# A product of 512 x 1024 fused weights and 512 x 768 activations, done as seven half-depth products of sums

### What does this kernel compute?

```python
# x: attention output, 2 x 768 x 512
h = np.maximum(x @ w_in, 0.0)                       # d_ff = 1024
u, v = h[..., :512], h[..., 512:]
v_n = (v - mu) / np.sqrt(var + 1e-06)
v_s = np.einsum('ts,bsd->btd', w_spatial, v_n) + b_spatial[None, :, None]
x = (u * v_s) @ moe_w_out
h = np.maximum(x @ moe2_w_in, 0.0)                  # d_ff = 1024
conv_out = sum(conv_w[k] * hp[:, k:k + S, :] for k in range(3))
out = (h / (1.0 + np.exp(-conv_out))) @ moe2_w_out
```

### What does the change do?

W (A below, used transposed) and g (B) are cut in 2 x 2 blocks: A in halves of depth and of output features, B in halves of depth and of tokens. The four output blocks are made of seven products of blocks or sums of blocks instead of eight (Winograd's form of Strassen's scheme):

S1 = A21 + A22, S2 = S1 - A11, S3 = A11 - A21, S4 = A12 - S2; T1 = B12 - B11, T2 = B22 - T1, T3 = B22 - B12, T4 = B21 - T2 (in the code's own order of indices). Sums are made in fp32 and then split in high and low.

The loop now walks units u = 0..7, each of two feature blocks (q and q + 4). A unit has seven products of six matmuls, in two banks; between them VectorE adds partial results out of PSUM, five adds of 384 columns. ScalarE makes the first tap and the high part of hg, which VectorE made before. The output of a unit is spread in four half `gate_out`s over the next units.

```diff
-            for G in range(B * GC + 2):
-                if G < B * GC:
-                    gate_in(G)
-                if G >= 2:
-                    gate_out(G - 2)
+            for u in range(NU):
+                gate_in(u, "P1")
+                gate_in(u, "P6")
+                if u >= 2:
+                    gate_out(2 * u - 3, 0)
+                gate_in(u, "P2")
+                gate_in(u, "P7")
+                if u >= 2:
+                    gate_out(2 * u - 3, 1)
+                gate_in(u, "P5")
+                gate_in(u, "P4")
+                if u >= 1:
+                    gate_out(2 * u - 2, 0)
+                gate_in(u, "P3")
+                if u >= 1:
+                    gate_out(2 * u - 2, 1)
+            for g in range(2 * NU - 3, 2 * NU):
+                gate_out(g, 0)
+                gate_out(g, 1)
```

The order of VectorE's queue in the last stage, which replaces `convolve(G)` and the gate of one block after the other:

```diff
+            for u in range(NU + 1):
+                last = 2 * (u - 1)
+                if u >= 1:
+                    gate(last)
+                    convolve(last + 1, 1)
+                    convolve(last + 1, 2)
+                if u < NU:
+                    add(u, "a16")
+                if u >= 1:
+                    gated_low(last)
+                    gate(last + 1)
+                if u < NU:
+                    add(u, "a167")
+                if u >= 1:
+                    gated_low(last + 1)
...
+                if u < NU:
+                    add(u, "c22")
+                    add(u, "c21")
...
+                    convolve(2 * u, 1)
+                    add(u, "c12")
+                    convolve(2 * u, 2)
```

ScalarE's queue, with the work that is new at the head of the stage (`wo2_top`, the high parts of w_out, 1024 columns each; `b1_top`, the high parts of the second batch's blocks, 768 columns each; GpSimd makes the low parts):

```diff
+            act.wait_ge(gated, 2 * B * FC)
+            for u in range(NU + 1):
+                last = 2 * (u - 1)
+                if u >= 1:
+                    sigmoid(last)
+                if u < NU:
+                    keep_p1(u)
+                if u == 0:
...
+                    wo2_top(0)
+                if u >= 1:
+                    gated_top(last)
+                    sigmoid(last + 1)
+                if u < NU:
+                    relu(u, "c11")
+                if u == 0:
+                    wo2_top(1)
+                if u >= 1:
+                    gated_top(last + 1)
+                if u == 1:
+                    wo2_top(2)
+                    wo2_top(3)
+                elif u == 2:
+                    for n in range(4):
+                        b1_top(n)
+                elif u == 3:
+                    b1_top(4)
+                    b1_top(5)
+                    b1_top(6)
...
+                if u < NU:
+                    relu(u, "c22")
+                    relu(u, "c21")
+                    tap(2 * u)
...
+                    relu(u, "c12")
+                    tap(2 * u + 1)
```

More of the change, by code:

```diff
@@ L291, in load_item @@
                 else:
-                    dst, src = stage[:, n % NST, :], (woT_in if what == "wo" else w_out2)[c]
+                    dst, src = stage[:, n % NST, :], woT_in[c]
                 sp.dma_start(dst, src).then_inc(stage_in[n % NST], 16)
@@ L450, in _ @@
                                 op=ALU.subtract).then_inc(vnl_ready, 1)
[L452 to L462, removed]
-                                op=ALU.subtract).then_inc(wo2_split, 1)
+            pool.wait_ge(S_ready, 4)
@@ new lines, in _ @@
+            wo2_low(0)
+            wo2_low(1)
+            pool.wait_ge(gated, 2 * B * FC)
+            pool.wait_ge(ring_done, done_count(LAST_S1))
+            b1_less(T1, B12, B11)
+            b1_less(T3, B22, B12)
+            wo2_low(2)
+            wo2_low(3)
+            pool.wait_ge(T1_ready, 1)
+            b1_less(T2, B22, T1)
+            b1_low(0)
+            b1_low(1)
+            pool.wait_ge(T1_ready, 3)
+            pool.wait_ge(product_done, product(HC - 1, "P6"))
+            b1_less(T4, B21, T2)
@@ L465, in _ @@
+            pool.wait_ge(T1_ready, 4)
+            for n in range(2, 7):
+                b1_low(n)
         @block.scalar
@@ L526, in _ @@
             for n, u in enumerate(seq[ATT:place["s", 0, 0, 0]]):
-                take(u)
+                if u[0] != "W" or a_block(*u[1:]) is not None:
+                    take(u)
                 if u[0] == "v" and u[2] >= 1:
@@ L564, in _ @@
-            take_h(0)
-            take_h(1)
-            for G in range(B * GC):
-                if G >= 2:
[L568 to L573, removed]
+            act.wait_ge(Wraw_ready, 6)
+            act.wait_ge(ring_done, done_count(LAST_W))
+            for o in A_ORDER:
+                if o in (S1, S2, S3, S4):
+                    act.wait_ge(S_ready, 4)
+                a.activation(A_h[:, o, :, :], A_raw[:, o, :, :], ACT.Copy).then_inc(Ah_ready, 1)
@@ new lines, in _, with out_copy @@
+            act.wait_ge(gated, 2 * FC)
+            act.wait_ge(ring_done, done_count(LAST_S0))
+            for o in B0_ORDER:
+                if o in (T1, T2, T3, T4):
+                    act.wait_ge(T0_ready, 4)
+                a.activation(b_high(0, o), b_raw(0, o), ACT.Copy).then_inc(B0h_ready, 1)
+            a.activation(warm[:, :], eps[:, :], ACT.Sigmoid)
+            def out_copy(b, m):
+                t = b * SC6 + m
+                act.wait_ge(s5_done, t + 1)
+                if t >= 4:
+                    act.wait_ge(out_sem[t % 4], 16 * (t // 4))
+                a.activation(obuf[:, t % 4, :], bank[m][:, :], ACT.Copy).then_inc(o_act, 1)
@@ new lines, in wo2_top, with b1_top @@
+            def wo2_top(n):
+                c = WO2_ORDER[n]
+                act.wait_ge(wo2_in[c], 16)
+                a.activation(wo2_h[c], wo2_raw[c][:, :], ACT.Copy).then_inc(wo2_high, 1)
+            def b1_top(n):
+                o = B1_HIGH[n]
+                if o in (T1, T2, T3, T4):
+                    act.wait_ge(T1_ready, {T1: 1, T3: 2, T2: 3, T4: 4}[o])
+                if o in (B22, T1, T4):
+                    act.wait_ge(product_done, product(HC - 1, {B22: "P1", T1: "P6", T4: "P2"}[o]))
+                a.activation(b_high(1, o), b_raw(1, o), ACT.Copy).then_inc(B1h_ready, 1)
@@ new lines, in keep_p1, with h_half, relu @@
+            def keep_p1(u):
+                act.wait_ge(product_done, product(u, "P1"))
+                if u >= 1:
+                    act.wait_ge(sum_ready, summed(u - 1, "c21"))
+                a.activation(t1[:, :], bank[6][:, 0:HS], ACT.Copy).then_inc(t1_ready, 1)
+            def h_half(u, side, n):
+                return hbuf[:, u % 2 * 2 + side, 1 + n * HS:1 + (n + 1) * HS]
+            def relu(u, name):
+                if name == "c11":
+                    act.wait_ge(product_done, product(u, "P2"))
+                    if u >= 2:
+                        act.wait_ge(hg_ready, 2 * (u - 2) + 2)
+                    a.activation(h_half(u, 0, 0), bank[6][:, 0:HS], ACT.Relu).then_inc(h_ready, 1)
+                else:
+                    act.wait_ge(sum_ready, summed(u, name))
+                    dst = h_half(u, *{"c12": (0, 1), "c21": (1, 0), "c22": (1, 1)}[name])
+                    a.activation(dst, dst, ACT.Relu).then_inc(h_ready, 1)
@@ new lines, in tap, with sigmoid @@
+            def tap(g):
+                u, side, gc = g // 2, 1 - g % 2, gate_row(g)
+                act.wait_ge(h_ready, relued(u, "c21" if side == 1 else "c12"))
+                if u == 0 and side == 1:
+                    act.wait_ge(hpads, 2)
+                if g >= 2:
+                    act.wait_ge(hgl_ready, g - 1)
+                a.activation(cbuf[:, side, :], hbuf[:, u % 2 * 2 + side, 0:S], ACT.Copy,
+                             scale=cw[:, gc:gc + 1]).then_inc(tap_ready, 1)
+            def sigmoid(g):
+                act.wait_ge(conv_ready, g + 1)
+                a.activation(cbuf[:, 1 - g % 2, :], cbuf[:, 1 - g % 2, :], ACT.Sigmoid).then_inc(sig_ready, 1)
@@ L575, in _ @@
+            for m in range(0, SC6, 2):
+                out_copy(1, m)
         @block.vector
@@ new lines, in _, with out_copy, h_half @@
+                if b == 0:
+                    dve.wait_ge(gated, 2 * FC)
+                    for n in range(4):
+                        b0_less(n)
+            def out_copy(b, m):
+                t = b * SC6 + m
+                dve.wait_ge(s5_done, t + 1)
+                if t >= 4:
+                    dve.wait_ge(out_sem[t % 4], 16 * (t // 4))
+                vv.tensor_copy(obuf[:, t % 4, :], bank[m][:, :]).then_inc(o_dve, 1)
+            def h_half(u, side, n):
+                return hbuf[:, u % 2 * 2 + side, 1 + n * HS:1 + (n + 1) * HS]
@@ new lines, in add @@
+            def add(u, name):
+                after, src, other, out = {
+                    "a16": ("P6", bank[7], t1[:, :], a16[:, :]), "a167": ("P7", bank[7], t1[:, :], a167[:, :]),
+                    "c22": ("P5", bank[6], a167[:, :], h_half(u, 1, 1)), "c21": ("P4", bank[7], t1[:, :], h_half(u, 1, 0)),
+                    "c12": ("P3", bank[6], a16[:, :], h_half(u, 0, 1))}[name]
+                dve.wait_ge(product_done, product(u, after))
+                if name == "a16":
```

(58 more changed lines are left out.)

343 lines of the change are left out of this document (190 added, 153 removed).

### What did one profiled run look like?

One profiled execution on the slowest core, in us unless ns is written; L12 is line 12 of the kernel. 1 busy time (PEld: TensorE's weight loads), 2 busy tenths in 40 slices (PEclk: granted clock), 3 DMA queues, 4 the chain that ended last, 5 costly groups with the idle time before them and its releaser, 6 DMA issues.

```text
span 344.0 us, 7123 instructions
## 1 busy us (share of the span) xinstructions
PE 334.8 (97%) x2886; PEld 301.1 (88%) x2886; DVE 211.6 (62%) x503; ACT 123.3 (36%) x364; POOL 117.5 (34%) x130
## 2 busy tenths in 40 slices
PE   6899899999999999999999999999999999999995
PEld 6787788789998899889999999999999999999984
DVE  5688686352149960663447975787666667755552
ACT  3678788655241332541111124212222233222212
POOL 7568697756449999100007900000000000000000
PEclk9999999999999999999999999999999999999999
DMA  7777887100404200371002000000000004000004
GB/s 250 202 241 232 257 252 243 56 2 3 124 0 115 85 0 2 99 216 54 0 0 52 11 2 1 0 2 0 0 2 0 0 32 152 0 2 0 1 2 184
DMA packets 9026, 24.72 MB, mean 72 GB/s; under 512 B 1185, under 2 KB 1185, under 8 KB 8993
## 3 DMA queue, kind: packets, MB, share of 16 engines
q1 hardware_dynamic: 8992, 24.26, 22.8%
HBM read 21.11 MB, written 3.15 MB: 71 GB/s over the span
## 4 chain that ended last, share of the span: by engine, by line
PE 87%; DMA 10%; SPq 1%; DVE 0%; issue 0%; DVEq 0%
PE bank L807 27%; PE bank L809 26%; PE bank L808 26%; DMA qT<-in_q 4%; PE bank L799 3%; DMA kT<-in_k 3%; DMA vw<-in_vw 3%; PE bank L786 2%; PE bank L766 2%; PE bank L857 1%; PE bank L776 1%; DMA out<-obuf 1%; PE bank L860 0%; SPq L282 0%; DVE obuf L710 0%; SPq L271 0%
## 5 line engine op out<-in xcount | busy, mean ns | idle before, releaser
L809 PE MATMUL bank<-g_h,W_l 128*128 128x384 f32 x128 | 43.0, 336 | 0.0
L808 PE MATMUL bank<-g_l,W_h 128*128 128x384 f32 x128 | 42.9, 336 | 0.0
L807 PE MATMUL bank<-g_h,W_h 128*128 128x384 f32 x128 | 42.9, 335 | 0.0
L513 ACT ACTIVATE P<-P,nmax 128x120 f32<-128x120 f32 x96 | 36.7, 384 | 15.0 <-DVE nmax L642 15.0
L809 PE MATMUL bank<-wo_h,hg_l 128*128 128x512 f32 x96 | 38.0, 396 | 0.0
L808 PE MATMUL bank<-wo_l,hg_h 128*128 128x512 f32 x96 | 38.0, 396 | 0.0
L807 PE MATMUL bank<-wo_h,hg_h 128*128 128x512 f32 x96 | 37.9, 395 | 0.0
L809 PE MATMUL bank<-wsT_h,vn_l 128*128 128x384 f32 x96 | 32.1, 334 | 0.0
L807 PE MATMUL bank<-wsT_h,vn_h 128*128 128x384 f32 x96 | 32.1, 334 | 0.0
L808 PE MATMUL bank<-wsT_l,vn_h 128*128 128x384 f32 x96 | 32.1, 334 | 0.0
L570 ACT ACTIVATE cbuf<-cbuf 128x768 f32<-128x768 f32 x16 | 13.5, 846 | 49.5 <-DVE cbuf L724 49.5
(11 more groups left out here) (111 smaller groups left out, 791.6 us busy)
## 6 DMA issues: line engine op xcount, KB each, us to landing
vw<-in_vw SPq DMA_DIRECT2D x16, 288.0 KB, 4.4
kT<-in_k SPq DMA_DIRECT2D x8, 384.0 KB, 5.5
qT<-in_q SPq DMA_DIRECT2D x8, 384.0 KB, 4.0
out<-obuf SPq DMA_DIRECT2D x12, 256.0 KB, 2.4
stage<-in_wsT SPq DMA_DIRECT2D x6, 384.0 KB, 3.1
stage<-in_w SPq DMA_DIRECT2D x4, 512.0 KB, 3.7
stage<-in_wo SPq DMA_DIRECT2D x4, 512.0 KB, 3.6
wi_most<-in_w_in SPq DMA_DIRECT2D x3, 512.0 KB, 5.9
```

The costliest lines, as they stand in the source:

```text
L513: a.activation(P[:, i % NP_, j, :], P[:, i % NP_, j, :], ACT.Exp, bias=nmax[:, c:c + 1], scale=-1.0, accum_out=rsum[:, c, 0:1]).then_inc(e ...
L807: t_.matmul(dst, lhs[0](c), rhs[0](c), start=first, stop=False)
L808: t_.matmul(dst, lhs[0](c), rhs[1](c), start=False, stop=False)
L809: ins = t_.matmul(dst, lhs[1](c), rhs[0](c), start=False, stop=last)
```

### What were the times without the change?

| what | value |
|---|---|
| time, median of 3 runs (lowest to highest) | 345.72 us (344.24 to 347.16) |
| span of the profiled execution | 344.0 us |
| PE busy | 334.8 us, 97% |
| PEld busy | 301.1 us, 88% |
| DVE busy | 211.6 us, 62% |
| ACT busy | 123.3 us, 36% |
| POOL busy | 117.5 us, 34% |
| chain that ended last, by engine | PE 87%, DMA 10%, SPq 1% |
| granted TensorE clock | 0.9 or more in all 40 slices |

### What happened to the run time?

Slower: a run takes 1.4% more time than it did.

The kernel after the change takes 349.74 us (median of 4 runs, 348.88 to 350.99), the one before, beside it, 344.98 us (343.86 to 347.16): a ratio of 1.0137, 95% interval 1.0094 to 1.018. The change makes it slower by 4.8 us, 1.4%. The prediction was 346.5 us, in a range of 339.5 to 353.

What follows compares the result with a forecast made beforehand. The prediction took TensorE to bound the last stage, at 0.174 us per matmul of 384 columns. Sum: 345.7 - 8.4 (saving) + 7.4 (waits) + 2 (GpSimd beside VectorE) = 346.7 us; predicted 346.5 us, 8 times in 10 between 339.5 and 353.

Steps and rivals of the forecast that it cites:

- three cases: Whole kernel's time against the one before: faster by over 1% chance 0.28, within 1% 0.43, slower by over 1% 0.29.
- The saving: Last stage, TensorE: one product in eight removed, 48 matmuls at 0.174 us, 8.4 us, all on the path.
- The loop of adds, Relu, taps, Sigmoid and gate: Last stage, steady state: 6.5 us through other engines plus TensorE's 8.6 us, 15.1 of a unit's 15.7 us, just fits.
- The waits of the first units and the rest: Last stage: 6.5 us waiting in units 0 and 1, 0.3 in unit 2, 0.6 before next to last output block; 7.4 us.
- GpSimd beside VectorE: Units 0 to 3: GpSimd's splits run beside chains through VectorE and seem to stretch its operations; 2 us.
- The range's faster side: VectorE keeps its pace beside GpSimd and the head loses only half of what was counted: about 340.5 us.

### Why was the prediction right, and where its sum was not?

The main cause of the slowdown is GpSimd's new work in the last stage: beside it VectorE's operations take 1.6 to 3.7 times as long, and TensorE waits for them. Seven products in place of eight save 8.35 us of TensorE's time, but TensorE then waits 13.9 us (low clock included) where it waited 0.4, so that the stage went from 134.0 to 139.1 us and the kernel from 345.0 to 349.7 us. With GpSimd's operations of that stage left out, and matmuls that read other tiles of the same size, the waits are 7.0 us and the kernel takes 343.1 us, 0.5% less than before the change. The other half of the waits comes from the first two of the eight units (a unit is one turn of the new loop, seven products), where TensorE has little to do until the first blocks have gone through Relu, taps, Sigmoid and gate.

The forecast of 346.5 us had the direction, but a loss of 0.8 us in place of 4.8. The likeliest of its three cases, within 1%, did not come: the measured time is 1.4% above the time before, a case that had a chance of 0.29. The range of 339.5 to 353 us held, but it was 13.5 us wide and reached from a clear gain to a clear loss. Three terms made its sum, and one of them carries nearly the whole difference.

- **The saving, predicted 8.4 us: right.** It was taken from the distance between matmul starts (0.174 us), not from their listed 0.33 us. Putting an eighth product back into each unit, with GpSimd's work left out, cost 8.4 us (343.1 to 351.5 us).
- **The loop of adds, Relu, taps, Sigmoid and gate fits into a unit in the steady state: right.** It was put at 15.1 of a unit's 15.7 us. Units 5 and 6, with GpSimd at rest, take 15.6 us with no wait, as their 42 and 36 matmuls alone do. The extra adds out of PSUM cost nothing there.
- **The waits of the first units and the rest, predicted 7.4 us: right.** With GpSimd's work left out there are 7.0 us of waits in the stage. Units 0 and 1 take 25.2 us (predicted 25.3) for 18.8 us of matmuls, the wait before the next to last block of output is 0.8 us (predicted 0.6), and unit 2 has none (predicted 0.3). The waits belong to the chain as a whole. Moving a single add ahead of the taps moved the wait from unit 1's first product (3.5 us) to its third (3.7 us); moving another, or filling the longest wait with matmuls, changed the stage by 0.5 us or less. Putting both queues of the first two units in order of need, with other reordering, took 5.3 us off the stage once GpSimd was quiet.
- **GpSimd beside VectorE, predicted 2 us: the term that was mis-sized.** It measured 6.9 us by the stage, 6.6 by the medians (349.7 to 343.1 us). The prediction took the stretch from a group's mean, 691 ns for 384 columns where 768 took 958. That mean hid it: of its six operations one ran beside GpSimd and took 1.39 us, five ran alone and took 0.55. In the trace of the kernel before:

```profile
192.50 2.08 DVE L684 TENSOR_TENSOR g_l<-gm,g_h 128x384 fp32r<-128x384 f32 x1
194.51 1.39 DVE L700 TENSOR_TENSOR gm<-gm,uT 128x384 f32<-128x384 f32 x1
...
198.49 0.55 DVE L700 TENSOR_TENSOR gm<-gm,uT 128x384 f32<-128x384 f32 x1
...
199.63 0.56 DVE L684 TENSOR_TENSOR g_l<-gm,g_h 128x384 fp32r<-128x384 f32 x1
```
```profile
194.10 1.38 POOL L460 CAST wo_h<-stage 128x1024 fp32r<-128x1024 f32 x1
195.56 2.59 POOL L462 TENSOR_TENSOR wo_l<-stage,wo_h 128x1024 fp32r<-128x1024 f32 x1
```

  So the factor was 2.5 and 3.7 there; in the new kernel taps took 1.66 to 2.88 us in place of 1.02. The steady loop, which had 0.6 us of slack in its 15.7, lost it in units 2, 3 and 4 (1.3, 2.3 and 1.3 us over); in units 0 and 1 some 2.4 us were lost. Two consequences were not counted at all. Once a wait was 3.3 us long, TensorE's clock fell to 1.2 GHz for the ten matmuls behind it, 1.6 us in all. And ScalarE and VectorE work their queues in order, so that what waits for GpSimd holds up what TensorE needs: in one reordering of the queues ScalarE stood for 4.26 us for a sum of GpSimd's, ahead of a Relu that TensorE's next unit hung on.
- **The range's faster side** (VectorE keeps its pace, half of the first units' waits lost, 340.5 us) was the right pair of conditions. With GpSimd's work left out and the queues in order of need, units 0 and 1 lost only 1.2 us in place of 6.5, and the kernel took 338.2 us.

The low clock was a consequence and no cause: with matmuls put into the wait the clock stayed at 1.00 there, fell to 0.79 behind the following waits, and the stage stayed at 139.2 us.

That the seven products are not at fault is shown by a version that has all of them, with the queues and the extra copies in order of need, and ten of GpSimd's fifteen operations on VectorE. It took 337.7 us, a ratio of 0.983 (0.9785 to 0.988) to the kernel before, with 1.5 us of waits. How its gain divides between the two parts was measured only with GpSimd's work left out (6.9 us for that, 5.3 us more for the order); the order with GpSimd at work as it was gained 1.2 us of stage. The move of GpSimd's work to VectorE was not run without the new order.

### What carries over to other kernels?

A saving on the engine that is the bound is worth the distance between its instructions, and the price is whatever chain through the other engines must now close within the shorter time: add that chain up for the steady state and, separately, for the first rounds, where there is nothing else for the bound engine to do. Elementwise work on GpSimd is not free because GpSimd is idle: here it made VectorE's operations out of SBUF beside it 1.6 to 3.7 times as long. So put it where VectorE reads PSUM or waits, or give it to VectorE outright. And fix such a chain as a whole; moving one member only moved the wait. When you price a stretch, look at single operations beside the other engine and without it; a group's mean mixes the two.

### What did the runs show of the hardware?

- VectorE operations beside back-to-back GpSimd subtractions of 768 fp32 columns: cast 0.56 to 2.07 us, multiply by a scalar 0.62 to 2.18, tap 1.02 to 2.46, subtraction 0.96 to 2.44 (all in the kernel before with extra GpSimd work). In the kernel after, the add with one input in PSUM stayed at 0.55 us beside GpSimd. Adding 31.6 us of GpSimd work to the kernel before lengthened it by 15.5 us. GpSimd's own operation of 768 columns took 1.8 to 2.6 us.
- The Trainium skill (SBUF — State Buffer, "Who interferes with whom") says that VectorE and GpSimd share a pair of SBUF ports under an exclusive lock: a VectorE instruction with two SBUF inputs contends with a GpSimd one that reads SBUF, one in a two-port mode holds or waits for the pair for a whole instruction, and one with at most one SBUF input outside those modes is left alone. The traces agree with both sides: beside back-to-back GpSimd operations of 1.8 to 3.0 us, VectorE's that ran wholly beside them became longer by 1.4 to 2.2 us each, and the add out of PSUM wasn't stretched at all. That the ports are the reason no run here isolates.
- TensorE worked at 1.2 GHz behind a wait of 3.3 us in the kernel after. Without GpSimd's work the granted clock of 214 to 222 us, with a wait of 2.7 us in it, was 1.00; with the eighth product, behind one of 2.6 us, it was 0.81. The Trainium skill (TensorE: Matmul & The Clock Gate, Part 1) says that the half clock is the default and activity lifts it; the run with matmuls in the wait agrees (1.00 in place of 0.79). What separates the 2.6 us from the 2.7 us case was not tested.
